# The product of k and the rough inverse of the squared prefix moves to GpSimd

**Profiler page.** How to read it: one execution, slowest core, us unless ns; L and a number is a source line. 1 busy time by engine, 2 the same in 40 slices (tenths; PEclk the granted TensorE clock), 3 DMA queues, 4 the chain that set the end, 5 groups by cost and what they waited for, 6 DMA issues and landing times.

```text
span 668.0 us, 9699 instructions
## 1 busy us (share of the span) xinstructions
PE 529.0 (79%) x3777; PEld 520.5 (78%) x3777; DVE 404.2 (61%) x686; ACT 265.4 (40%) x515; POOL 42.0 (6%) x59
## 2 busy tenths in 40 slices
PE   0049305059999992799999999199999999999998
PEld 0049304058999991699999998199999999999998
DVE  5799999996857657488878885524314402431331
ACT  2842127197211112466666663644215303511220
POOL 2000000000000003211111000620000000000000
PEclk9999997669999995699999999689999999999999
DMA  8990000116533213476777665310000000000000
GB/s 330 309 164 1 0 0 1 71 77 237 177 78 85 63 38 97 150 249 248 248 243 255 228 228 179 101 54 0 13 25 1 1 24 13 1 13 24 1 1 35
DMA packets 54395, 67.87 MB, mean 102 GB/s; under 512 B 25424, under 2 KB 44368, under 8 KB 53840
## 3 DMA queue, kind: packets, MB, share of 16 engines
q1 hardware_dynamic: 49456, 58.62, 28.2%
q0 software_dynamic: 1792, 5.51, 2.7%
q10 hardware_dynamic: 3104, 3.16, 1.3%
HBM read 53.12 MB, written 14.16 MB: 101 GB/s over the span
## 4 chain that ended last, share of the span: by engine, by line
PE 73%; DVE 4%; issue 3%; DMA 1%; ACT 1%; DVEq 0%; POOL 0%; POOLq 0%; ACTq 0%
PE bank L1423 33%; PE bank L1532 11%; PE bank L1454 10%; PE bank L1321 3%; PE bank L1382 3%; PE bank L1355 3%; PE bank L1384 3%; PE bank L1254 3%; PE bank L1367 1%; PE bank L1432 1%; DMA arena<-x_scratch,src_i 1%; DVE arena L871 1%; PE bank L1500 1%; PE bank L1409 0%; DVE arena L796 0%
## 5 line engine op out<-in xcount | busy, mean ns | idle before, releaser
L1423 PE MATMUL bank<-XNT,WG 128*128 128x384 f32 x432 | 84.5, 339 | 3.2 <-DVE XNT L1202 2.2
L1232 DVE TENSOR_TENSOR HF<-arena,bank 128x384 f32<-128x384 f32 x48 | 26.6, 554 | 99.0 <-PE bank L1423 97.5
L1423 PE MATMUL bank<-XNT,WV 128*128 128x384 f32 x432 | 83.1, 336 | 0.0
L1423 PEld LDWEIGHTS bank<-XNT,WG 128*128 128x128 f32 x432 | 76.6, 191 | 3.8 <-issue 2.5
L759 ACT ACTIVATE arena<-bank 128x384 f32<-128x384 f32 x48 | 23.6, 492 | 135.8 <-PE bank L1423 135.2
L1423 PEld LDWEIGHTS bank<-XNT,WV 128*128 128x128 f32 x432 | 76.3, 189 | 0.0
L1532 PE MATMUL bank<-WO,HT 128*128 128x384 f32 x432 | 75.5, 334 | 0.0
L1254 PE MATMUL bank<-ident,arena 128*96 128x128 f32 x192 | 29.5, 327 | 57.6 <-DVE arena L860 57.6
L1532 PEld LDWEIGHTS bank<-WO,HT 128*128 128x128 f32 x432 | 74.9, 188 | 0.0
L1254 PEld LDWEIGHTS bank<-ident,arena 128*96 128x96 f32 x192 | 26.2, 153 | 60.7 <-DVE arena L860 31.8
L1423 PE MATMUL bank<-XDT,W 128*128 128x256 f32 x576 | 72.1, 287 | 1.3 <-DVE XDT L1119 1.3
(11 more groups left out here) (167 smaller groups left out, 837.9 us busy)
## 6 DMA issues: line engine op xcount, KB each, us to landing
S<-in_moe_w_dram SPq DMA_DIRECT2D x32, 768.0 KB, 6.3
kh_scratch<-arena SPq DMA_DIRECT2D x4, 1152.0 KB, 4.2
arena<-kh_scratch SPq DMA_DIRECT2D x6, 576.0 KB, 4.8
y_scratch<-arena ACTq DMA_DIRECT2D x16, 192.0 KB, 5.6
arena<-in_a_re_dram SPq DMA_DIRECT2D x4, 576.0 KB, 7.4
arena<-in_a_im_dram SPq DMA_DIRECT2D x4, 576.0 KB, 8.5
arena<-in_q_dram SPq DMA_DIRECT2D x4, 576.0 KB, 13.4
arena<-in_k_dram SPq DMA_DIRECT2D x4, 576.0 KB, 16.9
```

The costliest lines, as they stand in the source:

```text
L1232: dve.tensor_tensor(HF[:, f % 2, :], SG[:, f % 2, :], bank[4 + f % 2][:, 0:TB], ALU.mult)\
L1423: last = pe.matmul(to, l, r, start=(n == 0), stop=(n == len(steps) - 1))
```

**Old kernel.**

| | before |
|---|---|
| time, median of 3 (lowest to highest) | 669.47 us (669.44 to 669.71) |
| the profiled execution's span | 668.0 us |
| TensorE matmuls busy | 529.0 us, 79% |
| VectorE busy | 404.2 us, 61% |
| ScalarE busy | 265.4 us, 40% |
| GpSimd busy | 42.0 us, 6% |
| chain that ended last | TensorE 73%, VectorE 4%, issue 3%, DMA 1%, ScalarE 1% |

**Computes.**

```python
mag = np.sqrt(a_re * a_re + a_im * a_im)
scale = np.minimum(mag, 0.999) / (mag + 1e-06)
a_re_n, a_im_n = (a_re * scale, a_im * scale)
for t in range(S):
    ar, ai = (a_re_n[:, :, t, :, None], a_im_n[:, :, t, :, None])
    new_re = ar * S_re - ai * S_im
    new_im = ar * S_im + ai * S_re
    kv = np.einsum('bhd,bhe->bhde', k[:, :, t], v[:, :, t])
    S_re, S_im = (new_re + kv, new_im)
    y[:, :, t] = np.einsum('bhd,bhde->bhe', q[:, :, t], S_re)
# x = y as rows of tokens; then _moe_ref(x, ...) and _moe2_ref(x, ...)
```

**Modification.** For each piece GpSimd multiplies k in place with ScalarE's rough inverse w, as soon as k is loaded and w is there. VectorE forms u = u*w, waits for GpSimd, and computes (2-u)*(k*w) in its second pass. The separate pass that multiplied the sharpened inverse with k is gone. The wait for k's load moves to GpSimd with the product.

```diff
--- before.py
+++ after.py
@@ -259,7 +259,7 @@
             inv_summed inv_ready
             a_scaled prefix_prod prefix_done q_scaled k_scaled inv_squares q_turned q_evac k_turned k_evac k_evac_late
             ends_ready ends_turned ends_evac min_ready min_turned safe_ready
-            kh_stored kh_stored_last ks_turned ks_evac sc_done sc_masked sums_done statex_ready sx_high sx_split swapped states_ready
+            k_weighted kh_stored kh_stored_last ks_turned ks_evac sc_done sc_masked sums_done statex_ready sx_high sx_split swapped states_ready
             y_done y_evac tile_scored
             general_in general_sqrt general_sq general_out general_stored general_prep
             general_step general_tile general_turned general_evac general_scored
@@ -439,6 +439,11 @@
                                     base=D, pattern=[[-1, R]], channel_multiplier=1))
             made(pool.iota(token_no[:], pattern=[[0, 1]], base=1, channel_multiplier=1,
                            allow_small_or_imprecise_dtypes=True))
+            for p in range(NPC):
+                rows = kk[:, p * PS:(p + 1) * PS, :].rearrange("p i d -> p (i d)")
+                pool.wait_ge(k_loaded[p], 16)
+                pool.wait_ge(s["inv_ready"], p + 1)
+                pool.tensor_tensor(rows, rows, TMP[:, p % 2, 1], ALU.mult).then_inc(s["k_weighted"], 1)
             pool.wait_ge(s["k_scaled"], NPC)
             made(pool.memset(carry_on, 1.0))
             for t, pattern in ((slot_no[:], [[1, MW]]), (expert_no, [[0, NX], [1, E]]), (tile_no, [[1, NX], [0, E]])):
@@ -864,9 +869,10 @@
 
                 u, w = TMP[:, p % 2, 0], TMP[:, p % 2, 1]
                 dve.wait_ge(s["inv_ready"], p + 1)
-                refine(w, u, u, 0.0)
-                dve.wait_ge(k_loaded[p], 16)
-                link(dve.tensor_tensor(steps(w), steps(w), part(kk, p), ALU.mult))
+                link(dve.tensor_tensor(u, u, w, ALU.mult))
+                dve.wait_ge(s["k_weighted"], p + 1)
+                link(dve.scalar_tensor_tensor(out=steps(w), in0=steps(u), scalar=2.0, in1=part(kk, p),
+                                              op0=ALU.subtract, op1=ALU.mult, reverse0=True))
                 dve.wait_ge(s["q_scaled"], p + 1)
                 dve.tensor_tensor(part(A, p), part(A, p), both(steps(w)), ALU.mult).then_inc(s["k_scaled"], 1)
 
```

**Outcome.** The kernel now needs 0.54% more time.

The changed kernel takes 673.08 us (672.84 to 673.36, 4 runs) where the kernel before takes 669.46 us (669.21 to 669.71, 4 runs): a ratio of 1.0054, 95% interval 1.0041 to 1.0066, or 3.6 us slower (2.7 to 4.4).

What follows compares the result with a forecast made beforehand. VectorE sets the pace until the last k scaling; four GpSimd products of 2.1 us against 5.6 us saved end it 2.7 us late: 669.5 + 2.7 = 672.2, with slower reads 672.5 us, range 666.4 to 675.0.

Steps and rivals of the forecast that it cites:

- the two engines don't overlap: At k's pieces: both engines read two operands, so VectorE stands still while GpSimd reads; 672.5 us, slower given 0.55.
- the passes before the transposes: VectorE at pieces 0 and 1: dropped multiplications with k, about 1.39 us each, let 2.8 us reach the end.
- the forecast's way to the other side: At k's pieces: GpSimd's reads cost VectorE nothing, and the kernel takes 666.7 us; faster given 0.33.
- The price of a product: GpSimd, 1152 columns: estimated 2.1 us with two inputs read one after the other, from 1.1 us for one input.
- The sum: VectorE's end near 158.7 instead of 156.0 us, 2.7 us late, added to the time: 669.5 + 2.7 = 672.2 us.
- reads "a little slower": GpSimd's products: reads a little slower than the 2.1 us estimate move the forecast from 672.2 to 672.5 us.

**Why the prediction was right, and where its sizes were off.**

The main cause: while GpSimd reads SBUF, VectorE's instructions with both inputs in SBUF stand still, and the other way round. Four products, 2.6 us long when nothing holds them up, cost VectorE 9.7 us (three of its instructions were 2.31, 2.41 and 2.35 us longer, and once it waited 2.60 us for the product), and the four passes that they replaced are worth only 5.6 us. So VectorE's last scaling of k came 4.0 us later, TensorE's last transposes 3.5 us later, and the kernel took 673.08 us instead of 669.46.

**That the two engines don't overlap was right.** The prediction took it that VectorE stands still while GpSimd reads. It was an assumption when it was made, since no row of the kernel before shows a GpSimd instruction that reads beside such a VectorE instruction. It is shown now. With VectorE's program as before and four GpSimd products that nobody waits for, the kernel took 677.35 us, 8.8 us more, and a VectorE step of 0.56 us took 2.35 us. With memsets instead, which read nothing and kept GpSimd busy for longer (3.3 us a piece), it took 668.88 us beside 668.78 for the kernel before, and the steps kept their 0.56 us. With GpSimd products beside VectorE instructions that take an input from PSUM, those kept their 0.55 and 0.62 us. In the changed kernel a product of 2.63 us that was there first lengthened VectorE's pass by 2.35 us, and a product that began together with a VectorE pass of 1.35 us took 3.87 us, 1.24 us more.

**That the passes before the transposes were worth 2.8 us was right, as far as it can be measured.** The prediction counted two of the four dropped passes, those ahead of TensorE's long row of transposes. With GpSimd's products left out and VectorE's shortened program kept, the last transposes on the chain ended 3.0 us earlier, 0.2 us of it gained before the change begins, and the time was 666.74 us, 2.1 us less (1.2 to 2.9). This was the forecast's way to the other side, 666.7 us; it needs a product that costs nothing, and beside such VectorE instructions no GpSimd instruction that reads was free: the shortest, a copy of 1.26 us, cost 0.82 us and more.

**The price of a product was set too low.** The estimate was 2.1 us, twice the time per column of a one-input GpSimd instruction; the product that began first took 2.63 us, the three that began while VectorE ran such an instruction, or together with it, 2.78, 2.93 and 3.86 us, and each cost VectorE 2.3 to 2.6 us. That put TensorE's start at 1.4 us late where it was 1.85, and VectorE's end at 2.7 us late where it was 4.0 (four products of 2.1 us less 5.6 us would have been 2.8). The way to the estimate was weak too: one GpSimd pass with one input, a multiplication by a constant, took 3.2 us and another, a copy, 1.3 us, so the time per column of one kind says little about another.

**The sum added VectorE's delay to the end one for one, and that was not quite so.** Before the change, k's transposes on the chain had ended 2.47 us after VectorE's last scaling. The last 16 of them belong to the last piece and can only follow it; they take about 2.0 us (1.96 in the changed kernel), so half a microsecond was slack. Of VectorE's 4.0 us, 3.5 arrived; TensorE, which had run without a break, now waited 1.67 us for the last scaling. The two errors of size worked against each other, and the last 0.3 us, for reads "a little slower", were a guess: that 672.5 us came to stand 0.6 us from the measured time is partly luck. The range from 666.4 to 675.0 was wide because it covered both answers to the one question of overlap.

**Most of the loss is not waiting for the product.** Of VectorE's 9.7 us, 7.1 stand inside its instructions and 2.6 in the one wait, which was itself 1.24 us longer because the product stood behind VectorE's pass. With GpSimd's product for pieces 0 and 1 alone, where it is ready 10 us before VectorE wants it, the kernel still took 2.3 us more than before; with pieces 2 and 3 alone, where VectorE does wait, 1.7 us more. By this an earlier product would have cost about the same, as long as VectorE had both inputs in SBUF at that time; the places tried are these alone.

**What to carry to other kernels.**

Before moving a pass from VectorE to GpSimd, ask what VectorE does meanwhile: beside instructions with both inputs in SBUF, a GpSimd instruction that reads takes nearly its whole length from VectorE (all but 0.2 to 0.6 us in these kernels), and it pays only if that is less than the pass that it replaces (here 2.3 to 2.6 us against 1.39). Memsets, and reads beside VectorE instructions that take an input from PSUM, cost VectorE nothing here. The cheaper gain was to look for work inside the chain that fits into a wait: moving five short instructions, 0.9 us in all, into one of 1.07 us gave 1.1 us (0.2 to 1.9).

**What was not expected of the hardware.**

- The exclusion itself is not shown as a wait. The instruction that stands still is recorded as longer: 0.56 us became 2.87 us on VectorE, and on GpSimd 2.63 became 3.87 us behind a VectorE pass of 1.35 us. A look at mean lengths by shape finds it. A look at waits finds only what follows from it, as VectorE's 2.60 us for the late product.
- A GpSimd multiplication of 128x1152 by a constant took 3.2 us, a copy 1.3 us, a product of two tensors 2.6 us, and a product of a tensor with itself 2.2 to 2.3 us. A bound from short select instructions (0.84 ns a column) fitted the copy and missed the multiplication nearly three times over; the kernel with four such multiplications took 680.80 us where 673.5 was expected.
- In the run with four unread products TensorE did its last transposes at a granted clock of 0.54 after 2.93 us of idleness, and 16 of them took 3.63 us instead of 1.96. The changed kernel waited 1.67 us at that place and kept a clock of 1.00, but so did the kernel with four multiplications by a constant, which waited 3.83 us there: the length of that wait alone doesn't decide, and what does stays open.
